# The fourth group of transposes drained by VectorE in the two opening slots, with the next unit phase's operations placed later

**Trace summary.** The page is one execution under the profiler, slowest core; times in us unless marked ns, Lnnn a source line. Parts: engine busy times, 40 slices in busy tenths (PEclk is TensorE's granted clock), DMA queues, the critical chain, the costliest instruction groups (busy, mean ns, idle before and its releaser), DMA issues.

```text
span 1343.7 us, 28933 instructions
## 1 busy us (share of the span) xinstructions
PE 1236.3 (92%) x12040; PEld 784.9 (58%) x12040; DVE 831.0 (62%) x1273; ACT 545.0 (41%) x1146; POOL 447.3 (33%) x654
## 2 busy tenths in 40 slices
PE   0476779999999999999999999999999999999999
PEld 0365646656565656666565656666565656666555
DVE  6988667674958657673958667573958565340101
ACT  2434453636363454545363354545363353421100
POOL 1505063543535250713535250714435350000000
PEclk9977789999999999999999999999999999999999
DMA  3941100101010201010010201011010100000000
GB/s 78 227 163 28 41 14 21 35 21 43 2 45 2 65 7 44 12 37 27 2 45 2 66 8 44 11 37 28 2 45 2 57 7 2 10 1 19 1 0 18
DMA packets 55522, 44.32 MB, mean 33 GB/s; under 512 B 39904, under 2 KB 45280, under 8 KB 55392
## 3 DMA queue, kind: packets, MB, share of 16 engines
q1 hardware_dynamic: 51936, 37.76, 11.0%
q10 hardware_dynamic: 3456, 4.72, 1.0%
HBM read 37.75 MB, written 7.08 MB: 33 GB/s over the span
## 4 chain that ended last, share of the span: by engine, by line
PE 71%; ACT 3%; DVE 3%; issue 1%; ACTq 0%; DVEq 0%
PE mo L555 23%; PE mo L569 17%; PE mo L562 12%; PE mo L576 7%; PE sc L647 3%; PE tr L613 2%; PE sc L676 1%; PE sc L653 1%; PE tr L696 1%; PE tr L666 1%; PE sc L640 1%; PE tr L705 1%; ACT MT L829 1%; ACT KT L827 1%; ACT L735 1%
## 5 line engine op out<-in xcount | busy, mean ns | idle before, releaser
L569 PE MATMUL mo<-x2T,w_sb 128*128 128x384 f32 x864 | 299.0, 494 | 0.0
L569 PEld LDWEIGHTS mo<-x2T,w_sb 128*128 128x128 f32 x864 | 157.9, 190 | 97.6 <-DVEq L956 1.3
L555 PE MATMUL mo<-xT,wv_sb 128*128 128x384 f32 x576 | 209.4, 500 | 1.7 <-DVEq L940 1.7
L555 PE MATMUL mo<-xT,wg_sb 128*128 128x384 f32 x576 | 202.6, 488 | 0.2 <-DVE xT L1071 0.2
L562 PE MATMUL mo<-h,wo_sb 128*128 128x384 f32 x576 | 198.8, 490 | 0.0
L555 PEld LDWEIGHTS mo<-xT,wg_sb 128*128 128x128 f32 x576 | 106.7, 190 | 67.9 <-issue 0.6
L562 PEld LDWEIGHTS mo<-h,wo_sb 128*128 128x128 f32 x576 | 104.8, 190 | 63.0 <-issue 1.6
L555 PEld LDWEIGHTS mo<-xT,wv_sb 128*128 128x128 f32 x576 | 103.5, 191 | 59.8 <-DVEq L940 2.3
L845 ACT COPY MK<-KT 96x768 f32<-96x768 f32 x80 | 73.8, 922 | 135.0 <-DVE KT L969 133.6
L979 DVE TENSOR_TENSOR QT<-QT,MB 96x768 f32<-96x768 f32 x96 | 101.6, 1058 | 30.9 <-PE sc L647 15.0
L735 ACT ACTIVATE h<-mo 128x384 f32<-128x384 f32 x96 | 47.1, 490 | 158.1 <-PE mo L555 157.6
(11 more groups left out here) (147 smaller groups left out, 1815.8 us busy)
## 6 DMA issues: line engine op xcount, KB each, us to landing
kn<-in_k_dram SPq DMA_DIRECT2D x16, 288.0 KB, 4.3
qn<-in_q_dram SPq DMA_DIRECT2D x16, 288.0 KB, 4.5
out_dram<-x2T ACTq DMA_DIRECT2D x24, 192.0 KB, 1.9
un<-in_a_re_dram SPq DMA_DIRECT2D x15, 288.0 KB, 3.2
un<-in_a_im_dram SPq DMA_DIRECT2D x15, 288.0 KB, 3.3
w_sb<-in_moe_w_dram SPq DMA_DIRECT2D x3, 1152.0 KB, 13.8
v_turned<-in_v_dram SPq DMA_DIRECT2D x8, 288.0 KB
vc<-in_v_dram SPq DMA_DIRECT2D x32, 72.0 KB, 2.3
```

The lines of the kernel that those rows point to most:

```text
L555: last = nc.tensor.matmul(mo[bank][:, 0:TOK], w[:, c, g * P:(g + 1) * P], xT[:, c, :], start=c == 0, stop=c == KM - 1)
L569: last = nc.tensor.matmul(mo[bank][:, 0:TOK], w3_sb[i][:, c, g * P:(g + 1) * P], x2T[:, c, :], start=c == 0, stop=c == KM - 1)
```

**Old kernel.**

| | us |
|---|---|
| time, median of 3 runs (lowest, highest) | 1344.52 (1343.97, 1344.58) |
| the profiled execution: its own time, its span | 1345.96, 1343.7 |
| busy: TensorE, VectorE, ScalarE, GpSimd | 1236.3, 831.0, 545.0, 447.3 |
| T0 of the first and of the second slot, first copy starts | 42.86, 102.62 |
| one copy of a T group, ScalarE | 0.36 to 0.37 |
| last copy of T5 starts, first and second slot | 54.14, 113.90 |
| first product with Q (L1085) starts, first and second slot | 56.48, 116.00 |
| last Q product (L979) starts, first slot; second slot (idle before it, for TensorE) | 86.53; 143.44 (1.30) |
| first feed-forward matmul starts | 158.69 |

**Task.**

```python
mag = sqrt(a_re * a_re + a_im * a_im)
scale = minimum(mag, 0.999) / (mag + 1e-06)
a = (a_re + 1j * a_im) * scale
for t in range(S):
    state = a[t][:, None] * state + outer(k[t], v[t])
    y[t] = q[t] @ state.real
x = y.transpose(0, 2, 1, 3).reshape(3072, 384)
g = x @ w_gate
x = (g * sigmoid(g) * (x @ w_val)) @ w_out
out = maximum(maximum(x @ w1, x @ w2), x @ w3) @ w_out2
```

**Modification.** In the first two slots VectorE drains group T3 in ScalarE's place. "M" and "W" move by 0.15 and 0.1 in the order. In the same slots "unit" moves to just before T3, the ScalarE step a2 behind the first score step, and d4, d5 and d6 to position 33.5 to 33.7, after the scans and ahead of the last Q (34.3) and the last L (34.5).

```diff
@@ early_attention
-    steps += [(4.0, "M"), (4.1, "W"), (6.9, ("B", 0)), *score_steps(9.5, 3.4, 5.1, 3.4)]
+    steps += [(4.15, "M"), (4.2, "W"), (6.9, ("B", 0)), *score_steps(9.5, 3.4, 5.1, 3.4)]
...
-    steps += [(5.2, "d6"), (20.9, "bp"), (21.7, "norm"), ...]
+    steps += [(33.7, "d6"), (20.9, "bp"), (21.7, "norm"), ...]
@@ order
         put(p, [(-40.0 * (EARLY - p) + at, a) for at, a in
-                ((0.1, "d1"), (0.2, "d2"), (0.3, "d3"), (0.4, "unit"), (2.5, "a2"), (2.6, "d4"), (2.7, "d5"))])
+                ((0.1, "d1"), (0.2, "d2"), (0.3, "d3"), (3.9, "unit"), (9.6, "a2"), (33.5, "d4"), (33.6, "d5"))])
@@ ScalarE
                 elif a[0] == "T":
                     i = a[1]
+                    if is_early(b, p) and i == TURNS // 2:
+                        return
@@ VectorE
+                elif a[0] == "T" and is_early(b, p) and a[1] == TURNS // 2:
+                    i = a[1]
+                    last_y(dve, b, p)
+                    dve.wait_ge(tr_filled[tr_at(p, i)], tr_value(b, p, i))
+                    for face in range(FACES):
+                        nc.vector.tensor_copy(tokens_by_face((KT, QT)[i // 3], face, i % 3 * 4),
+                                              turned(tr[tr_at(p, i)], face))
+                        ins = nc.vector.tensor_copy(tokens_by_face(MT, face, i % 3 * 4, i // 3 * 2 * CG, CG),
+                                                    turned(tr[tr_at(p, i)], face, E2, CG))
+                    ins.then_inc(tr_drained[tr_at(p, i)], 1)
```

More of the change, by code:

```diff
@@ L110, in early_attention @@
     steps = [(0.5 + 1.2 * i, ("T", i)) for i in range(TURNS)]
-    steps += [(4.0, "M"), (4.1, "W"), (6.9, ("B", 0)), *score_steps(9.5, 3.4, 5.1, 3.4)]
+    steps += [(4.15, "M"), (4.2, "W"), (6.9, ("B", 0)), *score_steps(9.5, 3.4, 5.1, 3.4)]
     steps += [(37.2, ("K", 0)), (37.3, ("K", 1)), (37.4, ("K", 2)), (38.5, "U"), (39.5, ("Y", 0)), (39.6, ("Y", 1))]
-    steps += [(5.2, "d6"), (20.9, "bp"), (21.7, "norm"), *((22.5 + 1.9 * i, ("scan", 2 ** i)) for i in range(6))]
+    steps += [(33.7, "d6"), (20.9, "bp"), (21.7, "norm"), *((22.5 + 1.9 * i, ("scan", 2 ** i)) for i in range(6))]
     steps += [(36.0, "pre"), (37.3, "c0"), (37.31, "c1"), (37.32, "c2"), (38.6, "rk"), (38.7, "rq")]
```

**Outcome.** The kernel needs nearly the same time, 0.39% more.

The changed kernel takes 1351.09 us in the median of 11 runs, against 1344.58 for the kernel before (11 runs). The two medians differ by 6.5 us; the ratio of the two kernels is 1.0039, 95% interval [1.0031, 1.0047], about 5.2 us. On another occasion the medians were 1351.19 and 1345.47 and the ratio 1.0034 [1.0020, 1.0047], about 4.6 us. Single executions of one kernel scatter by 3 to 5 us, so the size of the loss is known to about 1 us and its sign is sure.

What follows compares the result with a forecast made beforehand. VectorE was taken to bound the two opening slots: 4.2 - 1.1 - 0.4 = +2.7 us and 4.2 - 0.3 - 1.3 - 0.8 = +1.8, together 4.5, shaded to 4. Predicted 1348.5 us, range 1345.3 to 1351.5.

Steps and rivals of the forecast that it cites:

- The two opening slots set the pace, and the rest shifts as a block: Opening slots: VectorE, nearly without gaps, sets the pace; the TensorE stage after moves by what the two slots gain or lose.
- The head of the slot starts its score steps 2 and 3 us earlier: Slot head: with work removed there, the first product with Q starts 2 us earlier in the first slot, 3 in the second.
- 1.6 forecast: Slot head: VectorE's copies of the drained group, estimated at 1.6 us from ScalarE's copies.
- The gain becomes waiting at the normalise: VectorE's normalise in both slots: it waits for GpSimd's chain, which starts after "unit", so nearly all the gain becomes waiting.
- the prediction had 1.1 and 0.3: At the normalise: gain surviving because idle VectorE lets GpSimd run faster, 1.1 us in the first slot, 0.3 in the second.
- its rival: GpSimd's chain shortens by 2 and 3 us, late d4 to d6 fill more gaps; kernel near 1343 us; no separate chance.
- d4 to d6 cost 4.2 us behind that wait: Behind the normalise, ahead of the last Q and K products: d4 to d6 come back at 4.2 us in each slot.
- the last Q product no longer waited 1.3 us for TensorE: Second slot, last Q product: its earlier 1.30 us wait for TensorE is filled, taking 1.3 us off the loss.
- TensorE would be readier and give back 0.4 and 0.8 us: Opening slots: readier TensorE work gives back 0.4 us in the first slot and 0.8 us in the second.
- The shading from 4.5 to 4: Total loss of the two slots: 4.5 us lowered to 4, since the moved operations run without GpSimd beside them.

**Why the prediction was right.**

Main cause, as measured: the change takes d4, d5 and d6 (small operations that prepare the next slot's decay factors, 3.1 us of VectorE work in each of the two opening slots) from ahead of a wait and puts them behind it. The wait is that of VectorE's normalise for the end of GpSimd's chain of products. What the change wins ahead of the wait is mostly lost in waiting, and behind it VectorE has no gap of that size. The kernel became 5.2 us slower (ratio 1.0039, interval 1.0031 to 1.0047). With the same three operations placed directly ahead of that wait, and everything else as changed, the time was 1346.26 us, ratio to the kernel before 1.0005 (0.9996 to 1.0013). Part of the loss goes by way of TensorE's clock, as the last paragraph of this section says.

The forecast was 1348.5 us with a range up to 1351.5. The measured 1351.09 lies inside, near its upper end. Step by step:

- *The two opening slots set the pace, and the rest shifts as a block.* It held in the main: VectorE reached the third slot's turn of Q (the product that rotates the queries, near the start of a slot) 4.6 us later, and from 325 us on every Silu (ScalarE's activation in the feed-forward stage) was later by one and the same amount. But the block did not shift by 4.6: in the profiled executions the delay was 5.4 us at the first Silu and 6.6 from 325 us on. The step that failed is "shift as a block": there is a stretch of TensorE work at a lower granted clock in between, which no term stood for.
- *The head of the slot starts its score steps 2 and 3 us earlier.* Measured 1.4 in the first slot, 3.7 in the second (17.36 us from the turn of Q to the first product with Q before, 13.64 after). VectorE's four copies took 1.7 us, 1.6 forecast.
- *The gain becomes waiting at the normalise, since the operations that GpSimd's chain starts after do not move.* They stand later in the new order, but the chain started as before (8.7 us after the turn of K in the first slot, 7.5 us after the turn of Q in the second, in both kernels). The step held in the second slot: 0.20 us of idle time became 3.05. In the first slot the wait stayed at 2.60 us; the smaller gain went partly into an earlier wait for TensorE (0.94 us). In both, the normalise came only 0.5 and 0.6 us sooner; the prediction had 1.1 and 0.3. So its rival, in which the chain ends earlier by the whole head start of 2 and 3 us and the kernel gets faster, did not come true. With six of the chain's eleven links left out in both kernels, so that VectorE never waited for it, the loss at the third slot's turn of Q fell from 4.6 us to 1.2, and the normalise came 1.3 and 2.5 us sooner with the change, not 0.5 and 0.6; the loss in time was 1.5 us by the medians and 3.0 by the ratios. So it is shown in the traces that the wait for the chain swallows the gain.
- *d4 to d6 cost 4.2 us behind that wait.* Mis-sized: they measured 3.1 us in each slot. The sum had been read from the place where GpSimd's chain runs beside them; there the two small operations of d6 took 1.21 us, and behind the wait 0.62. In the second slot the last Q product no longer waited 1.3 us for TensorE, as forecast, and the stretch grew by 1.7.
- *TensorE would be readier and give back 0.4 and 0.8 us.* Wrong in sign: the stretch from the last K product to the turn of Q grew by 0.3 and 0.7 us. TensorE was readier, and its state updates (matmuls that VectorE's next step waits for) began 0.9 and 0.7 us sooner after that product. But they then took 4.05 us in each slot at half clock (granted clock 0.50 from 150 to 160 us), against 3.3 and 2.7 before. The sum had no term for the clock.

So the sum at the end of the two slots (4.5 us forecast, 4.59 measured) owes its closeness to two errors that cancel: d4 to d6 about 1.1 us too dear in each slot, TensorE's part 0.7 and 1.5 us too cheap. That is luck and not accuracy. The shading from 4.5 to 4 went the wrong way. Its reason was true (the moved operations are shorter with GpSimd idle), but the clock took more.

Of the two parts of the change, the new order with ScalarE's drain kept made 1349.32 us (ratio 1.0027), and the drain by VectorE alone 1346.16 us (ratio 1.0005, interval 0.9995 to 1.0016, not to be told from none).

How much of the 5.2 us is TensorE's clock stays open. Its matmul groups show the half clock in the slower kernels, but with the drain alone the first slot had it as well, with no d4 to d6 behind the wait, and no run held the clock while moving d4 to d6. With the three operations ahead of the wait the state updates ran at full clock (1.18 to 1.19 us a group), so that run gives back both parts at once. By the traces the clock's part is up to 2.1 us of the opening (the difference of the state updates: 8.10 against 5.96 us over both slots) and some tenths at the start of the feed-forward stage, where the changed kernel still had half clock between 162 and 164 us and the kernel before had full clock at its own first feed-forward matmul. The times of single executions agree with a part of that size: nine of the changed kernel with a mean granted clock of 0.972 or 0.973 took 1351.6 us on average, nine with 0.976 to 0.978 took 1350.1, and 25 of the kernel before with 0.977 or 0.978 took 1346.2. At a like mean clock some 3.9 us of the loss are left, an estimate from executions that were not made for it. The Trainium skill, page "TensorE: Matmul & The Clock Gate", section "What's actually happening", says that a half rate of 1.2 GHz is the state from which activity releases TensorE; the traces agree in the two levels, 1.2 us and 2.1 us for the same 12 matmuls.

**What to carry to other kernels.**

Before you move work later on an engine that is busy without gaps, find the next wait in its program order that something else ends: work ahead of that wait may be free, while the same work behind it is paid for, less the gaps that it fills there (3.1 us cost 3.1 in one slot and 1.7 in the other). The order of program steps is the lever: moving three operations from behind such a wait to directly ahead of it was worth about 4.5 us here, what it gave TensorE's clock included, with no operation changed. And price an operation at the place it goes to; a duration read beside a busy neighbour engine may not hold where the neighbour is idle.

**What the runs showed of the hardware that was not expected.**

VectorE and GpSimd slow each other. The same pair of small VectorE operations took 1.21 us beside GpSimd's chain and 0.62 after it. A link of GpSimd's chain is one 128x192 and one 128x96 operation. By the starts of consecutive links in the changed kernel's trace, the link beside VectorE's 96x1536 product took 3.2 us (3.1 in the second slot), and a link with VectorE partly idle 1.8 us:

```profile
55.17 2.10 POOL L387 TENSOR_TENSOR h<-h 128x192 f32<-128x192 f32 x1
57.34 0.98 POOL L388 TENSOR_TENSOR h<-h 128x96 f32<-128x96 f32 x1
58.40 0.59 POOL L387 TENSOR_TENSOR h<-h 128x192 f32<-128x192 f32 x1
...
66.02 0.64 POOL L387 TENSOR_TENSOR h<-h 128x192 f32<-128x192 f32 x1
66.74 0.98 POOL L388 TENSOR_TENSOR h<-h 128x96 f32<-128x96 f32 x1
67.80 0.59 POOL L387 TENSOR_TENSOR h<-h 128x192 f32<-128x192 f32 x1
68.46 0.39 POOL L388 TENSOR_TENSOR h<-h 128x96 f32<-128x96 f32 x1
```

The last link ran with VectorE idle (from 67.5 us on) and its two halves ended 1.05 us after its start. The Trainium skill, page "SBUF — State Buffer", section "Who interferes with whom", says that a VectorE instruction with two inputs in SBUF contends with a GpSimd instruction that reads SBUF. The trace agrees: the links were slow beside such products. With six of the eleven links left out for two slots, the kernel before became 4.8 us faster, where its two waits for the chain sum to 2.8; about 1 us of the rest is VectorE's shorter operations ahead of the second wait, and 0.7 lies behind the waits, where TensorE's state updates had the full clock.

Nor was it expected that a change of VectorE's order would reach TensorE's clock: the same four groups of state updates took 8.10 us with d4 to d6 late, 5.96 in the kernel before, and 1.18 to 1.19 a group with d4 to d6 ahead of the wait.
